# The first chunk's result written straight into the operand tile of the next layer, and the second operand tile loaded in two halves

## The diff under test

Chunk 0's values are copied from PSUM into six zero-padded tiles of 128 columns, whose columns are the rows of x that each pair of heads belongs to; ACT copies one half of the partitions and DVE the other. Y of chunk 0 is then 24 products with 128 weight columns, accumulated in three banks, one for each group of 128 features, and ACT and DVE write `x_hi` and `x_lo` for the first 256 columns from those banks; nothing of chunk 0 goes through DRAM. S of chunk 0, ACT's root and its copies of the next key scores move behind that. The low halves of `w_in` are made by column quarters, and the first sixteen H wait for a quarter at a time. SWITCH and the bounds of `merged` move. The x of tile 1 is loaded as two halves of the columns, the first from chunk 2 once the first sixteen H are done. The diff, cut to its core:

```diff
+        zeroed = [x_out[:, :], act[:, :, :].rearrange("p i c -> p (i c)"),
+                  qb[:, 0].rearrange("p g n t -> p (g n t)")[:, 0:TT_]]
+        padded = [buf.rearrange("p (e g b m) -> p e g b m", g=NG, b=NB, m=P) for buf in zeroed]
+        padded = [padded[0][:, e] for e in range(3)] + [padded[1][:, e] for e in range(2)] + [padded[2][:, 0]]
+        PIECES = [(n, k) for n in range(NP // NB) for k in range(2 * D * n // P, (2 * D * (n + 1) - 1) // P + 1)]
+        assert len(PIECES) == 6 and NP // NB * 2 * D == KM * P
...
-            return [("X", 0), ("lo", 0), ("lo", 1), ("lo", 2), ("T", 0), ("V", 0), ("root", 1), ("Y", 0), ("S", 0)]
+            return [("X", 0), ("lo", 0), ("lo", 1), ("lo", 2), ("lo", 3), ("T", 0), ("V", 0), ("Y", 0), ("root", 1)]
 
         def chain_end():
-            return [("Q", 1), ("R", 1), ("V", 1), ("Y", 1), ("S", 1)]
+            return [("S", 0), ("Q", 1), ("R", 1), ("V", 1), ("Y", 1), ("S", 1)]
...
-        EARLY, SWITCH = 0, 19
+        EARLY, SWITCH = 0, 28
...
-                steps = merged(first, chain_end(), 2, 17) + merged(rest, chain(1), 0, len(rest) - 9) + [("x", 1)]
+                steps = merged(first, chain_end(), 3, 24) + merged(rest, chain(1), 0, len(rest) - 7) + [("x", 1)]
...
-                steps = merged(steps, chain(t + 1), 4 if t == 1 else 2, 27) + [("x", t + 1)]
+                steps = merged(steps, chain(t + 1), 7 if t == 1 else 2, 28 if t == 1 else 27) + [("x", t + 1)]
...
+        def padded_values(x):
+            rows = slice(CK * x, CK * x + CK)
+            for e, (n, k) in enumerate(PIECES):
+                at = 2 * D * n + D * x - P * k
+                first, end = max(0, -at), min(D, P - at)
+                if first < end:
+                    src = four[rows, 0:NG, 0:NP * D].rearrange("p g (n b d) -> p n g b d", n=NP // NB, b=NB)
+                    yield padded[e][rows, :, :, at + first:at + end], src[:, n, :, :, first:end]
+        N_PAD = sum(1 for _ in padded_values(0))
...
+            def x_load(t, to):
+                sp.wait_ge(st_y, N_ST * (2 * t - (to.stop < TT_)))
+                sp.wait_ge(h_p, NF if to.stop < TT_ else step0(t))
+                cols = slice(t * TT_ + to.start, t * TT_ + to.stop)
                 for k in range(KM):
-                    sp.dma_start(x_hi[:, k, :].bitcast(F32), xh_v[:, k, cols]).then_inc(ld_x[k], 16)
-                    sp.dma_start(x_lo[:, k, :].bitcast(F32), xl_v[:, k, cols]).then_inc(ld_x[k], 16)
+                    sp.dma_start(x_hi[:, k, to].bitcast(F32), xh_v[:, k, cols]).then_inc(ld_x[k], 16)
+                    sp.dma_start(x_lo[:, k, to].bitcast(F32), xl_v[:, k, cols]).then_inc(ld_x[k], 16)
...
+                    if i == 3:
+                        x_load(1, slice(0, HALF_T))
...
-                    x_load(i)
+                    x_load(i, slice(HALF_T if i == 1 else 0, TT_))
...
+            for n, buf in enumerate(zeroed):
+                if n == 2:
+                    pool.wait_ge(kq_p, 4)
+                nc.gpsimd.memset(buf, 0.0).then_inc(pad_set, 1)
...
-            def weights(n):
-                src, raw, hi, lo = pieces[n]
-                pool.wait_ge(w_hi_set, n + 1)
-                for part in range(W_PARTS):
+            def weights(part):
+                for n in range(KM):
+                    src, raw, hi, lo = pieces[n]
+                    pool.wait_ge(w_hi_set, n + 1)
...
+                else:
+                    ae.wait_ge(pad_set, 3)
+                    ae.wait_ge(v_p, 4)
+                    for dst, src in padded_values(0):
+                        copy(dst, src).then_inc(vp_set[0], 1)
+                    ae.wait_ge(vp_set[1], N_PAD)
...
+            def x_first_high():
+                for k in range(KM):
+                    ae.wait_ge(y_p, k + 1)
+                    copy(x_hi[:, k, 0:HALF_T], BANKS["Y", 0][k][:, 0:HALF_T]).then_inc(xh0_set, 1)
...
                     root(i)
+                    if i == 1:
+                        key_scores(2)
+                        key_scores(3)
...
+            def values_padded():
+                ve.wait_ge(pad_set, 3)
+                ve.wait_ge(v_p, 4)
+                for dst, src in padded_values(1):
+                    nc.vector.tensor_copy(dst, src).then_inc(vp_set[1], 1)
+            def x_first_low():
+                for k in range(KM):
+                    ve.wait_ge(xh0_set, k + 1)
+                    nc.vector.tensor_tensor(x_lo[:, k, 0:HALF_T], BANKS["Y", 0][k][:, 0:HALF_T],
+                                            x_hi[:, k, 0:HALF_T].bitcast(F32), ALU.subtract).then_inc(xl0_set, 1)
...
+            def first_result():
+                pe.wait_ge(m_set, 2)
+                for done in vp_set:
+                    pe.wait_ge(done, N_PAD)
+                for k in range(KM):
+                    free_bank(BEFORE["Y", 0][k])
+                    mine = [e for e, piece in enumerate(PIECES) if piece[1] == k]
+                    for e in mine:
+                        for g in range(NG):
+                            for b in range(NB):
+                                col = CK * (NB * g + b)
+                                last = mm(BANKS["Y", 0][k][:, col:col + CK], padded[e][:, g, b, :],
+                                          mt[:, g, NB * PIECES[e][0] + b, :], (e, g, b) == (mine[0], 0, 0), (e, g, b) == (mine[-1], NG - 1, NB - 1))
+                    last.then_inc(y_p, 1 if k + 1 < KM else 2)
...
-                if i == 0:
-                    pe.wait_ge(w_lo_set, W_PARTS * KM)
-                if i < N0 and f == 0:
-                    pe.wait_ge(ld_x0[i // NF], 64)
+                if i < NF and f % (NF // W_PARTS) == 0:
+                    pe.wait_ge(w_lo_set, KM * (f // (NF // W_PARTS) + 1))
+                if i == NF:
+                    pe.wait_ge(ld_x0, 64)
                 cols, tok = slice(P * f, P * f + P), cols_of(i)
                 for k in range(KM):
+                    if i == 0:
+                        pe.wait_ge(xl0_set, k + 1)
                     if f == 0 and t:
-                        pe.wait_ge(ld_x[k], 32 * t)
+                        pe.wait_ge(ld_x[k], 32 * t + 32)
```

More of the change, by code:

```diff
@@ L152, in build @@
         y_p, yh_set, yl_set, st_y = sem("y_p"), sem("yh_set"), sem("yl_set"), sem("st_y")
+        pad_set, vp_set, xh0_set, xl0_set = sem("pad_set"), [sem("v_padded_0"), sem("v_padded_1")], sem("xh0_set"), sem("xl0_set")
         st_y0_hi = [sem("st_first_y_hi_g0"), sem("st_first_y_hi_g1")]
         st_y0_lo = [sem("st_first_y_lo_g0"), sem("st_first_y_lo_g1")]
-        ld_x0, ld_x = [sem("ld_x0_first"), sem("ld_x0_second")], [sem(f"ld_x_{k}") for k in range(KM)]
+        ld_x0, ld_x = sem("ld_x0_second"), [sem(f"ld_x_{k}") for k in range(KM)]
         h_p, relu_set, g_set, gh_set, gl_set = sem("h_p"), sem("relu_set"), sem("g_set"), sem("gh_set"), sem("gl_set")
@@ L279, in build @@
         BANKS["K", 2], BANKS["K", 3] = (4, 5), (6, 7)
-        for point in ("X", "T", "V", "Y"):
+        for point in ("X", "T", "V"):
             BANKS[point, 0] = (0, 1)
-        BANKS["Q", 0] = BANKS["S", 0] = (2, 3)
+        BANKS["Q", 0], BANKS["Y", 0] = (2, 3), (2, 0, 1)
         ring = [w for w in plan if w[0] in ON_PE and w not in BANKS]
@@ L315, in fill @@
                 nonlocal ve
-                while todo and free.get(todo[0][:3], 0) <= ve and ve + todo[0][3] <= until:
-                    ve += todo[0][3]
+                while todo and max(ve, free.get(todo[0][:3], 0)) + todo[0][3] <= until:
+                    ve = max(ve, free.get(todo[0][:3], 0)) + todo[0][3]
                     out.append(todo.pop(0)[:3])
@@ L340, in vector_order @@
                 if w == ("x", 0):
-                    pe, opening = max(pe, 70.5), False
+                    pe, opening = max(pe, 61.5), False
                 if what == "root":
@@ L348, in vector_order @@
                     free["gather", i // 2, 0] = pe + 1.6
-                if what in on_ve:
+                if what in on_ve or w == ("V", 0):
                     if what in us:
                         fill(pe - (0.0 if opening else 1.0))
-                    ve = max(ve, pe) + on_ve[what]
-                    if w not in (("R", 0), ("Q", 0), ("T", 0)):
+                    ve = max(ve, pe) + on_ve.get(what, 1.2)
+                    if w not in (("R", 0), ("Q", 0), ("T", 0)) and (what != "V" or i == 0):
                         out.append((what, i, 0))
@@ L370, in emptied @@
                     "R": [(r_set, 2 * n + half - 1)], "V": [(v_set, 2 * n + half + 1)],
-                    "S": [(s_set, 2 * n + half + 1)], "Y": [(yl_set, 2 * n + half + 1)]}[what]
+                    "S": [(s_set, 2 * n + half + 1)], "Y": [(yl_set, 2 * n + half - 1)] if n else [(xl0_set, half + 1)]}[what]
+        def padded_values(x):
[7 more added lines that the diff above has]
+        N_PAD = sum(1 for _ in padded_values(0))
         @block.sync
@@ L422, in y_store @@
                 for g in range(NG):
```

(81 more changed lines are left out.)

## The program it belongs to

```python
k_n = k / (norm(k) + 1e-6)
for t in range(S):
    y[:, :, t] = einsum('bhd,bhde->bhe', q[:, :, t], state)
    v_old = einsum('bhde,bhd->bhe', state, k_n[:, :, t])
    state = state + beta_t * einsum('bhd,bhe->bhde', k_n[:, :, t], v[:, :, t] - v_old)
x = y.transpose(0, 2, 1, 3).reshape(B * S, H * D)
g = relu(x @ w_in) ** 2;  x = g @ w_out                # 384 -> 2048 -> 384
h = max(x @ w1, x @ w2, x @ w3);  out = h @ w_out2     # 384 -> 768 -> 384
```

## Where the time went without the edit

| | before |
|---|---|
| device time, median of 3 | 901.74 us (898.7 to 902.28) |
| the profiled execution: device time / span | 899.78 / 898.0 us |
| PE busy | 850.4 us, 95% of the span, 10240 instructions |
| PE weight load busy | 726.4 us, 81% |
| DVE / ACT / POOL busy | 425.3 (47%) / 328.4 (37%) / 186.3 us (21%) |
| mean granted PE clock | 0.968 of full |
| chain that ended last | PE 88%, DVE 6%, DMA 3%, POOL 1%, issue 1%, ACT 1% |

### One profiled run, no edit

One profiled execution on the slowest core, in us unless ns is written; L12 is line 12 of the kernel. 1 busy time (PEld: TensorE's weight loads), 2 busy tenths in 40 slices (PEclk: granted clock), 3 DMA queues, 4 the chain that ended last, 5 costly groups with the idle time before them and its releaser, 6 DMA issues.

```text
span 898.0 us, 23071 instructions
## 1 busy us (share of the span) xinstructions
PE 850.4 (95%) x10240; PEld 726.4 (81%) x10240; DVE 425.3 (47%) x602; ACT 328.4 (37%) x572; POOL 186.3 (21%) x159
## 2 busy tenths in 40 slices
PE   4349899999999999999999999999999999999998
PEld 4339899888888888878888887888888888888887
DVE  6987757844675587358741102223232322323332
ACT  3334454454335434543444446542121212212111
POOL 1166533132213231323132223410000000000000
PEclk7568999999999999999999999999999999999999
DMA  9532425502451245124503055020020202010011
GB/s 298 183 90 64 125 82 153 177 2 86 129 162 52 82 128 167 36 82 134 172 24 95 11 186 196 0 96 11 1 71 0 71 1 72 1 36 0 7 30 36
DMA packets 51667, 75.16 MB, mean 84 GB/s; under 512 B 5616, under 2 KB 33136, under 8 KB 51184
## 3 DMA queue, kind: packets, MB, share of 16 engines
q1 hardware_dynamic: 49856, 72.80, 27.1%
q10 hardware_dynamic: 1712, 0.89, 0.4%
HBM read 54.79 MB, written 18.87 MB: 82 GB/s over the span
## 4 chain that ended last, share of the span: by engine, by line
PE 88%; DVE 6%; DMA 3%; POOL 1%; issue 1%; ACT 1%; SPq 0%; ACTq 0%; POOLq 0%; DVEq 0%
PE att L1055 48%; PE acc L1055 40%; DMA x_lo<-x_lo_scratch 1%; POOL act_lo L559 1%; DMA w_raw<-in_w 1%; DVE tt L927 1%; DVE tb L910 1%; DVE rw L906 1%; DMA qb<-in_k_t 0%; DVE tx L918 0%; DVE gb L831 0%; DMA ka<-in_k_t 0%; DVE gb L796 0%; DMA x_lo_scratch<-y_lo 0%; DVE rw L895 0%
## 5 line engine op out<-in xcount | busy, mean ns | idle before, releaser
L559 POOL TENSOR_TENSOR act_lo<-act,act_hi 128x512 fp32r<-128x512 f32 (+1 forms) x112 | 134.7, 1204 | 370.5 <-ACT act_hi L579 356.9
L579 ACT ACTIVATE act_hi<-act 128x512 fp32r<-128x512 f32 (+1 forms) x142 | 82.8, 583 | 209.7 <-DVE act L1041 118.4
L1041 DVE TENSOR_TENSOR act<-att,act 128x512 f32<-128x512 f32 x72 | 49.8, 692 | 177.9 <-PE att L1055 177.9
L1055 PE MATMUL acc<-act_hi,w_out_hi 128*128 128x512 f32 (+1 forms) x336 | 126.0, 375 | 1.0 <-POOL act_lo L559 0.5
L1055 PE MATMUL acc<-act_lo,w_out_hi 128*128 128x512 f32 (+1 forms) x336 | 121.3, 361 | 0.0
L1055 PE MATMUL acc<-act_hi,w_out_lo 128*128 128x512 f32 (+1 forms) x336 | 121.3, 361 | 0.0
L1055 PEld LDWEIGHTS acc<-act_hi,w_out_hi 128*128 128x128 f32 x336 | 63.8, 190 | 14.1 <-POOL act_lo L559 3.5
L1055 PE MATMUL att<-x_hi,w_in_hi 128*128 128x512 f32 (+1 forms) x168 | 63.3, 377 | 9.6 <-DMA x_lo<-x_lo_scratch 9.6
L1055 PEld LDWEIGHTS acc<-act_hi,w_out_lo 128*128 128x128 f32 x336 | 63.9, 190 | 9.7
L1055 PEld LDWEIGHTS acc<-act_lo,w_out_hi 128*128 128x128 f32 x336 | 63.9, 190 | 8.4
L668 ACT ACTIVATE act<-act 128x512 f32<-128x512 f32 (+1 forms) x112 | 63.9, 571 | 3.6
(11 more groups left out here) (124 smaller groups left out, 1511.6 us busy)
## 6 DMA issues: line engine op xcount, KB each, us to landing
kb<-in_k_t SPq DMA_DIRECT2D x26, 192.0 KB, 3.4
qb<-in_q_t SPq DMA_DIRECT2D x24, 192.0 KB, 3.5
bv<-in_v_tok SPq DMA_DIRECT2D x12, 384.0 KB, 3.0
kn<-in_k_tok SPq DMA_DIRECT2D x12, 384.0 KB, 3.9
x_hi_scratch<-y_hi SPq DMA_DIRECT2D x48, 96.0 KB, 2.2
x_scratch<-x_out SPq DMA_DIRECT2D x6, 768.0 KB, 3.7
out<-x_out SPq DMA_DIRECT2D x47, 96.0 KB, 2.2
x_lo_scratch<-y_lo SPq DMA_DIRECT2D x44, 96.0 KB, 2.2
```

The costliest lines, as they stand in the source:

```text
L559: nc.gpsimd.tensor_tensor(slot(act_lo, i), slot(act, i), slot(act_hi, i).bitcast(F32), ALU.subtract).then_inc(gl_set, 1)
L579: return nc.scalar.activation(dst, src, ACT.Copy, scale=scale)
L1041: nc.vector.tensor_tensor(a, hid2[(3 * i + j) % 4][:, :], a, ALU.max).then_inc(max_set, 1)
L1055: return nc.tensor.matmul(dst, lhsT, rhs, start=start, stop=stop)
```

## Measured

The edit cost 1.4% of the run time.

The changed kernel takes 913.08 us in the median of four runs (909.61 to 916.15). The kernel before, timed beside it, takes 900.22 us (898.39 to 902.28). The ratio is 1.0143, with a 95% interval of 1.012 to 1.0166: slower by 1.4%, where 894 us was forecast. The profiled execution of the changed kernel has a span of 907.8 us, 9.8 us above that of before.

What follows compares the result with a forecast made beforehand. PE was taken to bound the kernel from the first H on, a chain of small steps before it. The terms 7.2 - 1.1 + 1.0 + 0.8 gave 7.9 us saved, or 893.8; predicted 894 us, range 890.5 to 898.

Steps and rivals of the forecast that it cites:

- What bounds the kernel there: Around the first H: PE bounds the kernel from the first H on; before that, a chain of small steps does.
- The copies ahead of the result: Ahead of Y of chunk 0: five padded copies each on ACT and DVE, about 2 us in place of 0.86.
- The price of the result: Y of chunk 0: 24 products at the old pace of 0.126 us for each four, 3.0 us, ending at 59.4.
- The start of the first H: After Y, with the split pipelined by feature group: first H near 59.8 us, 7.2 us earlier.
- The inverse: On DVE, ahead of tx: it begins a little later, without lengthening PE's wait on tx much.
- the strongest way to the other side: Later inverse for chunks 2 and 3: PE waits for DVE at X, some 12 us, 906 us; slower by over 0.5%: 0.05.
- The wait on tx itself: PE's 2.3 us wait on tx stays about as it is, since X is put later in the plan.
- S of chunk 0: It ran in the gap before the first H and now takes PE time, a loss of 1.1 us.
- The sooner full clock: First products of H: a shorter gap before them may bring PE's full clock sooner, a gain of 1 us.
- The halves of x: At tile 1: PE's wait of 1.9 us for x should lose 0.8 us.

## Review

### Why the prediction was wrong

The forecast was 894 us, in a range of 890.5 to 898. The kernel took 913.08, beside 900.22 for the kernel before.

**What bounds the kernel there.** I had said: from the first H on, PE; before it, a chain of small steps. That is half of it. The inverse of the next group of chunks (2 and 3) runs on VectorE beside the first H, and PE needs its last step, the transpose tx. Before the change tx ends at 104.1 us and PE waits 2.3 us for it. In the changed kernel tx ends at 117.6; with chunk 0's products on the quarters of the array at 111.7; with ACT's root for the next keys put back ahead of them at 112.3; with both at 110.6; with both and all the old bounds of the merging at 109.1. In none does it come at 104 or sooner, and no version with the padded result is faster than the kernel before.

**The copies ahead of the result, forecast at 2 us.** Right in size: the products of the result start at 55.77 us, 1.7 us behind the end of those of the values at 54.07.

**The price of the result, forecast at 3.0 us. This step failed first.** It was measured at 10.49 us until its last value was there; the 48 records start 0.213 us apart. Two errors are in it. A record is not a product: the profile has two records for each fp32 product of this kernel, so the 64 records of before were 32 products, four of which took 0.251 us and not 0.126; 24 products on the whole array, each taken to cost what four on the quarters did, are 6.0 us. And the pace of the quarters does not carry over to the whole array. Each of the 24 products has 64 moving columns but 128 weight columns, the padding included, and needs them loaded afresh. The weight loads follow one another without a gap from start to end of the stretch (start us, us, engine, line, operation, count):

```profile
55.74 5.20 PEld L1094 LDWEIGHTS att<-mt,x_out 128*128 128x128 f32 x24 [1.83 <-issue]
60.82 3.53 PEld L1094 LDWEIGHTS att<-mt,act 128*128 128x128 f32 x16
64.23 1.83 PEld L1094 LDWEIGHTS att<-mt,qb 128*128 128x128 f32 x8
65.94 0.33 PEld L1094 LDWEIGHTS att<-x_hi,w_in_hi 128*128 128x128 f32 x1
66.15 0.33 PEld L1094 LDWEIGHTS att<-x_lo,w_in_hi 128*128 128x128 f32 x1
```

From 55.74 to 65.94 are 10.20 us for 48 loads, 0.213 us each. With the same values cut into 48 products of 64 weight columns on the four quarters of the array, the same 64 moving columns and the same granted clock of 0.50, one quarter took a record every 0.108 us. So the 64 moving columns do not set the pace; the piece of the array that is loaded does. The Trainium skill says on its page "TensorE: Matmul & The Clock Gate", in the section "LDWEIGHTS (loading the stationary operand)", that such a load takes about the number of weight columns over 1.2 in nanoseconds, 107 for 128 columns. The trace agrees in the proportion, 0.213 us for 128 columns and 0.108 for 64, but has twice the figure. The half clock may be the reason for the two; no run here has this load at the full clock. Cut into quarters the result took 3.7 us in all. Its 96 records of 0.108 us would be 10.4 us one after another (an estimate from that pace), so what the quarters save is the running side by side, four at a time, which the padding had given up. The page "TensorEngine Tiling (Array Packing)" of the Trainium skill, section "Key Properties", says that different tiles can load weights and multiply in parallel; the trace agrees, with 96 records in 3.7 us.

**The start of the first H, forecast 7.2 us earlier.** It came 1.0 us earlier, at 66.01 instead of 67.02, and PE then stood 1.0 us for ACT's key-score copies, so the second H starts at 69.23, where it started at 69.08 before. The saving was eaten by the products (10.49 us for 2.01). Computing the result on the quarters, and nothing else altered, took the ratio to the kernel before from 1.0143 to 1.0047, which is 8.7 us of 901.

**The inverse, forecast to begin "a little later". This step failed too, and it is the second cause.** The change puts ACT's root and key-score copies and DVE's third gather behind the split. DVE's x_lo waits for x_hi, which waits for the slow products, and all that stands behind them on their engines comes later too: the norm, with which the inverse begins, starts at 68.73 us instead of 59.09, and tx ends 13.5 us later. With root and copies put back and the slow products kept, the norm starts at 60.04 and the ratio falls from 1.0143 to 1.0065, 7.0 us of 901. The wait on tx itself did stay about as forecast, 2.5 us for 2.3, because X was put later in the plan; the loss turned up on other waits (8.9 us listed between 70 and 300 us, for 4.2 before). I had named the late inverse as the strongest way to the other side, with PE waiting at X for a time of 906 us, and held it for unlikely.

**What the forecast left out: VectorE's own pace.** From norm to tx, VectorE's instructions for the inverse alone take 29.8 us before and 37.2 after, the waits and the work between them not counted. Its TENSOR_REDUCEs take the same 10.8 us in both; its TENSOR_TENSORs grow from 15.1 to 22.3. The same instruction, before and after, and POOL beside the second:

```profile
78.59 1.23 DVE L895 TENSOR_TENSOR rw<-tb,gb 128x1024 f32<-128x1024 f32 x1
...
94.88 1.17 POOL L578 TENSOR_TENSOR w_out_lo<-w_out_raw,w_out_hi 128x384 fp32r<-128x384 f32 x1
...
95.19 1.93 DVE L918 TENSOR_TENSOR rw<-tb,gb 128x1024 f32<-128x1024 f32 x1
97.16 1.22 DVE L923 TENSOR_REDUCE rw<-rw 128x64 f32<-128x1024 f32 x1
```

Between 50 and 130 us of the changed kernel, 16 of the 21 single TENSOR_TENSORs that overlap an instruction of POOL are over 15% longer than the shortest of the same shape in any of the runs, and 1 of the 8 that do not; before the change it is 1 of 7 and none of 14. So the stretching goes with POOL. What decides which of the two engines is held up, and why it was rarely VectorE before, no run here shows.

**S of chunk 0, forecast at 1.1 us.** Mis-sized a little: 1.6 us.

**The sooner full clock, forecast at 1 us.** Missed in the changed kernel: the first H did not come sooner by much, and the pitch of the products shows the full clock from 73.6 us on, where it was there at 72.3 before. With the result on the quarters and the first H at 61.31 it was there at 65.8, so the direction was right for the gap that I had expected.

**The halves of x, forecast at 0.8 us.** The mechanism was right. Alone on the kernel before they are worth 2.7 us (ratio 0.997, interval 0.9957 to 0.9984), and the wait of 1.9 us vanishes. In the changed kernel the listed waits on x_lo between 180 and 300 us are 1.1 us, where the tile that had waited 1.9 us before now begins at 180.88.

**The main cause of the measured outcome** is then the form of chunk 0's result, 24 products with 128 weight columns that took 10.49 us at half the clock in place of 2.01, and, nearly as large, the late start of the next inverse behind it. With both mended the kernel took 902.47 us beside 901.25 (ratio 1.0012, interval 0.9998 to 1.0027): 11.8 of the 12.9 us that the ratio of 1.0143 stands for.

**Why it still did not win, with the first H 4.4 us sooner, is argued and not shown.** In that kernel tx ends at 110.6 us, 6.5 later than before: the norm starts at 63.07, behind x_lo and not ahead of it (4.0 us later), the inverse's own instructions take 34.1 us for 29.8, and VectorE's waits and other work between them are 1.9 us less. Of the 10.8 us that PE waits between 70 and 300 us there, only 0.6 are on tx; if it meets the lateness, it does so as waits on other things. With all the old bounds of the merging put back, the same inverse stood in the way openly: PE waited 11.1 us in one piece for tx, while VectorE was busy for 10.66 of 11 us, and came back at a granted clock of 0.50, for 903.75 us beside 900.87. That points at VectorE's chain as the limit to what an earlier first H is worth. Not tried was a version in which that inverse itself is made sooner or shorter, or POOL's work is moved away from it. Nor was the padded result tried without the halves of x; if these are worth there what they are worth alone, 0.3%, the rest of the change still costs about 0.4% with both parts mended.

### What to carry to other kernels

A round trip through memory may hide work that other engines do in its shadow; before you remove it, list what stands behind it on each engine and when that work would be done afterwards. Price a matmul by the form that it will have (weight columns, whole array or quarters, its own load each time), from rows of the same form, and count what a record of the profile is before you divide by it. When PE starts sooner, look for the next producer that it meets, here an inverse on VectorE with 42 us from its first scaling to tx, and move that first. And when the time of a chain on VectorE is carried over from one trace to another, compare its instructions one by one with what POOL does beside them.

### What the runs showed of the hardware

Padding weights with zeros to fill the array is not free: an fp32 product with 128 weight columns and 64 moving ones took 0.425 us at a granted clock of 0.50 (10.20 us for 24), as long as two records of 256 moving columns, while on four quarters 48 products of 64 by 64 took 3.7 us, 0.077 each.

A wait can cost more than its length, and its length does not say how much. After PE's wait of 11.1 us the granted clock stayed at 0.50 through the window from 109 to 117 us, some 4 us of work more. But with the result alone on the quarters, where the waits near 110 us are 2.4 and 0.4 us, the clock was 0.50 too from 112 to 120 us. With root put back as well, waits of up to 2.6 us left the window from 180 to 300 us at 1.00.

VectorE's TENSOR_TENSOR of two 128 x 1024 inputs took 1.23 us alone and 1.93 us beside instructions of POOL; its TENSOR_REDUCE over as many elements took 1.22 us with POOL busy or not.
